# A delta-rule attention stage: base level from SBUF, work moved to GpSimd and ScalarE, a new order on VectorE

## The diff under test

The base level's matrix is taken from nA in SBUF with no product in TensorE; the sum of squares is partly added on GpSimd; the coefficients are multiplied into R on GpSimd, and T1 becomes a plain copy on ScalarE; the order of VectorE's list changes; the clears of US go to GpSimd; the filler products go; the splitting of MLP weights into high and low parts is spread over more steps. Core of the diff:

```diff
@@ gpsimd
+            if not I(n, 1):
+                for step in range(2):
+                    half = D >> step + 1
+                    pool.wait_ge(ksq_done, 3 * n - 1 + step)
+                    pool.tensor_tensor(ksq[:, :, 0:half], ksq[:, :, 0:half], ksq[:, :, half:2*half], ALU.add).then_inc(ksq_done, 1)
+        def weigh(m, b, h):
+            if h == 0: pool.wait_ge(lo_done[1], min(NCH, m + 2) * 2)
+            pool.wait_ge(r_done[h], m + 1)
+            pool.tensor_tensor(R[h][:], R[h][:], coef[:, b, units(h)].unsqueeze(2).to_broadcast([128, HP, D]), ALU.mult).then_inc(rs_done, 1)
+        for h in range(2):
+            pool.memset(US[h][:, 0], 0.0).then_inc(us_clear, 1)
         def body(n, b, rnd, par):
+            if not I(n, 1):
+                for h in range(2): weigh(n - 1, (b - 1) % NBUF, h)
+                if left(n, 1): values(n + 1, *at(b, rnd, 1))
             if left(n, 2): square(n + 2, *at(b, rnd, 2))
             if left(n, 1):
                 for h in range(2): low(n + 1, 1 - par, h)
             if left(n, 2):
+                pool.wait_ge(lo_done[1], n * 2 + 4)
+                coefs(pool, n + 2, at(b, rnd, 2)[0])
                 scales(n + 2, at(b, rnd, 2)[0])
-                values(n + 2, *at(b, rnd, 2))
@@ scalar
+        def solution(m, h):
+            act.wait_ge(c_mm[h], m + 1)
+            act.wait_ge(u_mm[h], m)
+            act.activation(T1[h][:], pa[h], ACT.Copy).then_inc(t1_done[h], 1)
@@ vector
         def start(n, h):
-            dve.wait_ge(b_mm[h], n + 1)
+            dve.wait_ge(a_done[h], n * 2 + 2)
-            dve.copy_predicated(V[h][:, 0], mask(0), whole(h)).then_inc(v0_done[h], 1)
+            dve.copy_predicated(T0[h][:], mask(0), nA[h][:]).then_inc(v0_done[h], 1)
             dve.wait_ge(v0_done[h], n + 1)
-            dve.transpose(T0[h][:], V[h][:, 0]).then_inc(t0_done, 1)
+            dve.transpose(V[h][:, 0], T0[h][:]).then_inc(t0_done, 1)
@@ vector, body
                     rhs(m, bm, h)
-                    scaled(m, bm, h)
                 grow(n, 0, h)
...
-            if more: matrix(n + 1, nb, 1, 0)
-            else: next(late)
             for h in range(2):
                 turn(n, 1, h)
                 grow(n, 2, h)
-            if more: matrix(n + 1, nb, 1, 1)
-            else: next(late)
-            if chain: state(m, bm, 0)
-            for h in range(2): grow(n, 3, h)
-            if chain: state(m, bm, 1)
+            for q in range(2):
+                if more: matrix(n + 1, nb, 1, q)
+                else: next(late)
+            for h in range(2):
+                grow(n, 3, h)
+                if chain: state(m, bm, h)
             if left(n, 2): square_sums(n + 2)
+            if more: start(n + 1, 0)
             for h in range(2): grow(n, 4, h)
-            if not chain:
-                for h in range(2):
-                    dve.memset(US[h][:, 0], 0.0).then_inc(us_clear, 1)
-                    dve.memset(US[h][GAP, 1:NBUF, 1], 0.0).then_inc(us_clear, 1)
-            if more:
-                for h in range(2): start(n + 1, h)
-            if left(n, 2): coefs(n + 2, at(b, rnd, 2)[0])
+            if more: start(n + 1, 1)
+            if left(n, 2): inverse(n + 2)
             for h in range(2): residue(n, h)
@@ tensor
-        pe.wait_ge(hl_clear, 1)
-        keep_on(vps[:, 0], 12)
-            if h == 0: keep_on(vps[:, 1], 4)
-                    if m == h == 0: keep_on(chn[0], 8)
                     chain_ks(m, bm, h)
-                    if m == h == 0: keep_on(chn[1], 10)
                     newton_c(m, h)
-            if not chain: keep_on(chn[0], 6)
-            if more: base(n + 1, 1 - par, 0)
-            if more: base(n + 1, 1 - par, 1)
             level_p(n, par, 2, 1)
+            level_t(n, 2, 0)
             if more: gram(n + 1, nb, nr, 1, 1)
-            for h in range(2): level_t(n, 2, h)
+            level_t(n, 2, 1)
@@ MLP, scalar and vector
+SPLIT = {0: 3, 2: 4, 4: 5, 5: 6, 6: 7, 7: 8}
-            if b == 0 and f + 3 < WPART - 1: weight_high(f + 3)
+            if b == 0 and f in SPLIT: weight_high(SPLIT[f])
@@ experts, tensor
-            if I(n, 1): keep_on(4)
+            if I(n, 1): keep_on(2)
```

More of the change, by code:

```diff
@@ L39, in const_table @@
     j = np.arange(C)[None]
-    cols = [j == i, -1.0 * (j < i), j > i]
-    for s in [1] + LEVELS:
+    cols = [j == i, -1.0 * (j < i), j > i, (i // 2 == j // 2) & (j < i)]
+    for s in LEVELS:
         cols.append((i // (2 * s) == j // (2 * s)) & (j % (2 * s) >= s) & (i % (2 * s) < s))
@@ L71, in mask @@
     def mask(l): return cst[:, (3+l)*C:(4+l)*C].bitcast(U32).unsqueeze(1).to_broadcast([128, HP, C])
-    eye16 = sb("eye16", [128, C], F16); nid16 = sb("nid16", [128, 128], F16)
+    nid16 = sb("nid16", [128, 128], F16)
     kvraw = place("kvraw", [128, NBUF, 2, NP, D], Map.XT); kraw = kvraw[:, :, 0]; vraw = kvraw[:, :, 1]; beta = sb("beta", [128, NBUF, NP])
@@ L97, in attention @@
     gp_mm = sem2("gp_mm"); bank_read = sem2("bank_read"); a_done = sem2("a_done"); cm_done = sem("cm_done"); hi_done = sem2("hi_done"); lo_done = sem2("lo_done")
-    b_mm = sem2("b_mm"); v0_done = sem2("v0_done"); t0_done = sem("t0_done"); turn_done = sem2("turn_done")
+    v0_done = sem2("v0_done"); t0_done = sem("t0_done"); turn_done = sem2("turn_done")
     p_mm = sem2("p_mm"); v_done = sem2("v_done"); tt_mm = sem2("tt_mm"); t_mm = sem2("t_mm"); tt_cp = sem2("tt_cp"); t_cp = sem2("t_cp")
     e_mm = sem2("e_mm"); e_cp = sem2("e_cp"); c_mm = sem2("c_mm"); t1_done = sem2("t1_done")
-    ks_mm = sem2("ks_mm"); r_done = sem2("r_done"); u_mm = sem2("u_mm"); u_cp = sem2("u_cp"); s_mm = sem2("s_mm"); s_done = sem2("s_done"); y_mm = sem2("y_mm");
+    ks_mm = sem2("ks_mm"); r_done = sem2("r_done"); rs_done = sem("rs_done"); u_mm = sem2("u_mm"); u_cp = sem2("u_cp"); s_mm = sem2("s_mm"); s_done = sem2("s_done"); y_mm = sem2("y_mm");
     y_out = sem2("y_out")
@@ L114, in whole, with coefs @@
     def whole(q): return wide[:, q].rearrange("p u k c -> p (u k) c")
+    def coefs(eng, n, b):
+        eng.wait_ge(scale_step, 3 * n + 2)
+        eng.tensor_tensor(brinv[:], kinv[:], beta[:, b], ALU.mult).then_inc(scale_step, 1)
+        eng.wait_ge(scale_step, 3 * n + 3)
+        eng.tensor_tensor(coef[:, b], kinv[:], brinv[:], ALU.mult).then_inc(coef_done, 1)
     def sync(sp, late):
@@ L219, in low @@
                 elif h == 1: pool.wait_ge(lo_done[0], n * 2 + 2)
-                elif left(n, 1): pool.wait_ge(ksq_done, n + 2)
+                elif left(n, 1): pool.wait_ge(ksq_done, 3 * n + 4)
                 else: pool.wait_ge(vn_done, n + 1)
                 pool.tensor_tensor(HL[h][par][rows[g], 1, :, g], nA[h][rows[g]], HL[h][par][rows[g], 0, :, g], ALU.subtract).then_inc(lo_done[h], 1)
+        def weigh(m, b, h):
+            if h == 0: pool.wait_ge(lo_done[1], min(NCH, m + 2) * 2)
+            pool.wait_ge(r_done[h], m + 1)
+            pool.tensor_tensor(R[h][:], R[h][:], coef[:, b, units(h)].unsqueeze(2).to_broadcast([128, HP, D]), ALU.mult).then_inc(rs_done, 1)
         for h in range(2): clear(h, 0)
@@ L229, in gpsimd @@
         for h in range(2): low(0, 0, h)
+        pool.wait_ge(lo_done[1], 2)
+        coefs(pool, 1, 1)
         scales(1, 1)
+        for h in range(2):
+            pool.memset(US[h][:, 0], 0.0).then_inc(us_clear, 1)
         values(0, 0, 0)
         values(1, 1, 0)
+        for h in range(2):
+            pool.memset(US[h][:, 1:NBUF, 1], 0.0).then_inc(us_clear, 1)
         def body(n, b, rnd, par):
+            if not I(n, 1):
+                for h in range(2): weigh(n - 1, (b - 1) % NBUF, h)
+                if left(n, 1): values(n + 1, *at(b, rnd, 1))
             if left(n, 2): square(n + 2, *at(b, rnd, 2))
@@ L237, in body @@
             if left(n, 2):
+                pool.wait_ge(lo_done[1], n * 2 + 4)
+                coefs(pool, n + 2, at(b, rnd, 2)[0])
                 scales(n + 2, at(b, rnd, 2)[0])
-                values(n + 2, *at(b, rnd, 2))
         iterations(pool, body)
-        pool.wait_ge(lo_done[1], NCH * 2)
+        next(late)
+        for h in range(2): weigh(NCH - 1, (NCH - 1) % NBUF, h)
     def scalar(act, late):
@@ L271, in scalar @@
         act.wait_ge(const_in, 16)
-        for l in range(NL - 1):
+        for h in range(2): preset(T0[h][:])
+        for l in range(1, NL - 1):
             for h in range(2): preset(V[h][:, l])
@@ L278, in scalar @@
         for h in range(2): preset(V[h][:, NL])
+        root(1)
         for h in range(2): preset(E[h][:])
-        root(1)
+        act.wait_ge(masks_in, 16)
+        act.activation(nid16[:], ident, ACT.Copy, scale=-1.0).then_inc(const16, 1)
         def body(n, b, rnd, par):
@@ L283, in body @@
             chain = not I(n, 1); more = left(n, 1)
+            for h in range(2):
+                if chain: solution(m, h)
             for h in range(2): tt_copy(n, 0, h)
@@ L297, in body @@
                 tt_copy(n, 3, h); t_copy(n, 3, h)
+            if left(n, 2): root(n + 2)
```

(77 more changed lines are left out.)

## The program it belongs to

```python
k_n = k / (norm(k) + 1e-6)                  # 4 x 8 heads, 768 steps, 48 wide
for t in range(768):
    y[t] = q[t] @ state
    state = state + beta[t] * outer(k_n[t], v[t] - k_n[t] @ state)
x = reshape(y)                              # 3072 x 384
x = (silu(rms(x) @ w_gate) * (rms(x) @ w_val)) @ w_out
for e in range(8):                          # each token goes to its best expert
    out[mask] = gate * sigmoid * (relu(x[mask] @ w1[e]) @ w2[e])
```

## Where the time went without the edit

| what | value |
| --- | --- |
| median of 3 runs | 1112.48 us (1110.83 to 1115.85) |
| the profiled execution's own time | 1107.77 us |
| its span | 1105.9 us |
| mean granted TensorE clock | 0.981 |
| TensorE matmul busy over the span | 1055.1 us (95%) |
| VectorE busy | 621.5 us (56%) |
| ScalarE busy | 406.0 us (37%) |
| GpSimd busy | 383.8 us (35%) |
| granted clock, 0 to 20 us and 20 to 42 us | 0.80 and 0.87 |
| two chunks, nA's first write at 105.13 and at 152.97 us | 47.84 us |
| `grow`'s predicated copy (L349), mean of one | 676 ns |

### Profiler output for the unedited kernel

How to read it: one execution, slowest core, us unless ns; L and a number is a source line. 1 busy time by engine, 2 the same in 40 slices (tenths; PEclk the granted TensorE clock), 3 DMA queues, 4 the chain that set the end, 5 groups by cost and what they waited for, 6 DMA issues and landing times.

```text
span 1105.9 us, 29208 instructions
## 1 busy us (share of the span) xinstructions
PE 1055.1 (95%) x12666; PEld 935.1 (85%) x12666; DVE 621.5 (56%) x1144; ACT 406.0 (37%) x680; POOL 383.8 (35%) x322
## 2 busy tenths in 40 slices
PE   7899999999899999999999999999989999999996
PEld 5688888888788788888888888887979999999995
DVE  7899998999765525426235235253524455444521
ACT  5456655555544422222213213222322333323310
POOL 7334433432221321431422422324333444344521
PEclk8999999999899999999999999999989999999998
DMA  7233333343325103000100000000044452344100
GB/s 200 60 76 84 90 83 78 88 101 100 103 74 154 57 15 143 22 8 29 29 30 8 22 29 1 1 29 1 22 167 124 161 160 90 94 140 164 53 16 28
DMA packets 41832, 81.14 MB, mean 73 GB/s; under 512 B 9455, under 2 KB 29695, under 8 KB 41688
## 3 DMA queue, kind: packets, MB, share of 16 engines
q1 hardware_dynamic: 36840, 68.62, 21.0%
q0 software_dynamic: 4864, 10.65, 3.5%
HBM read 65.07 MB, written 15.58 MB: 73 GB/s over the span
## 4 chain that ended last, share of the span: by engine, by line
PE 78%; DVE 13%; issue 4%; DMA 2%; POOL 1%; ACT 1%; SPq 0%; DVEq 0%; POOLq 0%
PE gps L1124 12%; PE vps L1124 12%; PE ops L1226 12%; PE vps L1237 11%; PE ops L1140 11%; DVE V L349 3%; PE vps L435 2%; PE ops L525 2%; DVE KQ L337 2%; PE gps L449 2%; PE ops L1161 2%; PE vps L439 2%; DVE T L354 2%; PE ops L508 1%; PE ops L435 1%
## 5 line engine op out<-in xcount | busy, mean ns | idle before, releaser
L830 POOL TENSOR_TENSOR hl<-hf,hh 128x512 fp32r<-128x512 f32 x62 | 81.0, 1306 | 267.2 <-ACT hh L908 267.2
L1124 PE MATMUL gps<-XT,WG 128*128 128x512 f32 x648 | 162.7, 395 | 1.6 <-POOL XT L819 1.6
L1124 PE MATMUL vps<-XT,WG 128*128 128x512 f32 x648 | 158.9, 390 | 0.2 <-DVE xt L957 0.2
L1124 PEld LDWEIGHTS vps<-XT,WG 128*128 128x128 f32 x648 | 121.5, 188 | 25.8 <-DVE hf L1050 0.6
L1124 PEld LDWEIGHTS gps<-XT,WG 128*128 128x128 f32 x648 | 119.5, 188 | 24.9 <-POOL XT L819 1.7
L1046 DVE TENSOR_TENSOR gs<-gps,sig 128x512 f32<-128x512 f32 x72 | 49.7, 690 | 149.7 <-ACT sig L901 149.6
L258 ACT ACTIVATE Tt<-vps 128x512 f16<-128x512 f32 x120 | 71.4, 596 | 125.3 <-PE vps L435 122.5
L1105 DVE SCALAR_TENSOR_TENSOR h2l<-vps,h2h 128x480 fp32r<-128x480 f32 x64 | 42.0, 656 | 110.9 <-ACT h2h L940 110.9
L1140 PE MATMUL ops<-WO,hh 128*128 128x400 f32 x480 | 97.8, 345 | 2.2 <-POOL hl L830 2.2
L1140 PEld LDWEIGHTS ops<-WO,hh 128*128 128x128 f32 x480 | 87.9, 188 | 8.0 <-POOL hl L830 3.6
L940 ACT ACTIVATE h2h<-vps 128x480 fp32r<-128x480 f32 x64 | 36.4, 569 | 154.3 <-PE vps L1237 154.2
(11 more groups left out here) (184 smaller groups left out, 2061.8 us busy)
## 6 DMA issues: line engine op xcount, KB each, us to landing
raw<-in_w_experts SPq DMA_DIRECT2D x32, 768.0 KB, 6.9
kvraw<-in_k SPq DMA_DIRECT2D x24, 192.0 KB, 2.4
kvraw<-in_v SPq DMA_DIRECT2D x24, 192.0 KB, 2.5
x<-Y SPq DMA_DIRECT2D x48, 96.0 KB, 2.3
xr<-x SPq DMA_DIRECT2D x24, 192.0 KB, 2.4
KQ<-in_k_feat SPq DMA_DIRECT2D x22, 192.0 KB, 3.1
KQ<-in_q_feat SPq DMA_DIRECT2D x22, 192.0 KB, 3.6
x<-yo SPq DMA_DIRECT2D x5, 768.0 KB, 3.5
```

What stands on the lines that cost most here:

```text
L830: pool.tensor_tensor(low(n), hf[:, f % 2], high(n), ALU.subtract).then_inc(hl_done, 1)
L1124: mm = pe.matmul(out, WG[:, f // 4, 2 * lo + which, k*512+(f%4)*128:k*512+(f%4+1)*128], X[:, par, k], start=(k == 0 and i == 0), stop=(k = ...
```

## Expected

In the twelve chunks TensorE (22.18 of 24.00 us) and VectorE (22.72) were both nearly full. Chunks 0 to 4 us, start 8 less 3, MLP splits under 1: 5 to 6 us below 1112.5, so 1106.5 us, range 1096 to 1116.

## Timing with the edit

Faster: a run takes 1.4% less time than it did.

The changed kernel took 1097.66 us in the median of its first 4 runs, the kernel before 1113.13 us (4 runs), a ratio of 0.986 with an interval of 0.983 to 0.989. Single runs of one kernel lie far apart: 31 runs of the kernel before went from 1101.6 to 1123.0 us. Measured once more beside 19 runs of the kernel before, the unaltered changed kernel took 1099.3 us (10 runs) and the kernel before 1110.4 us: 11.1 us less, ratio 0.991 (0.988 to 0.994). The profiled executions have spans of 1105.9 and 1096.2 us, 9.7 us apart. So some 10 to 11 us are the change's; the first four runs of the kernel before lay high.

What follows compares the result with a forecast made beforehand.

Steps and rivals of the forecast that it cites:

- the term of the sum for the chunks after the start: Eleven chunks after the start: the base product's gain eaten by a new wait, leaving about 0 to 4 us.
- a new wait of 0.8 us a chunk: TensorE ahead of the last level's product, behind VectorE's new order of about 5.4 us: about 0.8 us.
- the 0.7 us of the base product: TensorE's list in each chunk: base product leaves, 0.41 us for each half, some 0.7 us a chunk when pipelined.
- taking work off the path at the start: Start: US clears, fillers and the two first base products; some 8 us leave the path, 3 us come back.
- a clock that rises later: Start, TensorE: without fillers its clock may come up later, put at 3 us back.
- VectorE's shorter list: Each chunk: VectorE loses the scaling, two small products and most of the sum of squares, about 2.3 us.
- The MLP splits: MLP stage: moving the weight splits was held to be worth under 1 us.
- GpSimd had room in a steady chunk: Chunks: GpSimd, busy 9.13 of 24.00 us, takes some 3.5 us more and has room for it.
- The warned way to the other side: Last-level wait 1.4 us, clock low through second chunk: about 1119 us; no own chance, slower overall 0.13.

## Afterwards

### Why the prediction was right in direction and wrong in size

The forecast was 5 to 6 us less; the first comparison gave 15.5 us less, the longer one 11.1, the profiled pair 9.7. All of them lie inside the stated range of 1096 to 1116 us. The direction and the main cause held, the size was off by about two. The step that failed is the term of the sum for the chunks after the start. It stood at about nothing, because a new wait of 0.8 us a chunk was to eat the 0.7 us of the base product that leaves TensorE; the traces show 4.8 us less there.

**Main cause: the start, as forecast.** The prediction put a net 5 us on taking work off the path at the start: VectorE's four clears of the state US, and TensorE's filler products, whose result nobody reads. The third chunk began 5.3 us earlier, more than half of the profiled pair's 9.7. With the clears alone put back on VectorE in the changed kernel it began 5.5 us later and the kernel took 1105.7 us instead of 1097.7 to 1099.3; with the fillers alone put back it began 3.2 us later and the kernel took 1101.4 us. The two overlap and don't add: in the kernel before, with both moved and nothing else, the third chunk began 3.1 us earlier than in the one trace of the kernel before and 5.8 us earlier than in another trace with the old start.

**The start's sum came out, its terms did not.** Some 8 us were to leave the path, and 3 us, a size taken from no row, were to come back through a clock that rises later. In the kernel before TensorE's list shows this:

```profile
39.45 0.63 PE L485 MATMUL vps<-Tt,HL 128*128 128x64 f16 x16
41.79 1.90 PE L530 MATMUL ops<-HL 128*128 128x512 f16 x8 [1.72 <-DVE US L418]
43.62 1.14 PE L499 MATMUL ops<-US,KQ 48*64 48x48 f32 x32
```

The clears last 3.4 us (4.3 with the gaps between them), but TensorE had work of the first chunk until 40.1 us and waited only 1.72 us for them. The fillers cost 1.8 us (41.79 to 43.62) and 2.3 us (44.69 to 46.95) more. So 5.8 us left the path there, and the first chunk itself ended 0.4 us later (40.5 against 40.1 us), although other fillers and the two first base products had left it as well. That 5.8 less 0.4 is close to 8 less 3 is in part luck.

**The later clock is there.** The 128x64 products last 0.61 us in the changed kernel until about 36 us, where the kernel before had 0.41 us from 22.9 to 31 us and 0.61 us again at 33 us. But the second chunk's first write came only 0.6 us later (24.93 against 24.30 us). With the fillers put back into the changed kernel, the six in the first chunk (2.7 us on the path) paid for themselves, as the chunk ended 0.4 us earlier with them; the eighteen behind it took 4.0 us and gave 0.4 us back. That these products run at half of full speed is seen from their length, while the window over that stretch shows a granted clock of 1.00. The window from 12 to 37 us, and three groups of eight such products, all of the changed kernel:

```profile
12.00:37.00 25.00, 19.06 (x362) 16.70 (x358) 20.64 (x42) 14.68 (x28) 22.43 (x23) 1.00 0.65 153
```

```profile
29.04 0.61 PE L458 MATMUL vps<-Tt,HL 128*128 128x64 f16 x8 [0.31 <-ACT Tt L284]
...
46.04 0.41 PE L458 MATMUL vps<-Tt,HL 128*128 128x64 f16 x8
...
297.98 0.61 PE L458 MATMUL vps<-Tt,HL 128*128 128x64 f16 x8
```

The group at 297.98 us stands where the granted clock falls to 0.50 (window from 298 to 304 us), and has the length of the one at 29.04 us. The Trainium skill, "TensorE: Matmul & The Clock Gate", section "Part 1: The HAM clock gate", says that the clock starts at 1.2 GHz and that activity raises it to 2.4, and that the trace's clock events have been seen to be unreliable. The trace agrees on both: the lengths fall from 0.61 to 0.41 us later on, and the granted clock of the window contradicts the lengths in it.

**The steady chunk: both terms were too large.** The prediction named a new wait of about 0.8 us ahead of the last level, because on VectorE both state updates and one half's base copy now stand ahead of that level's copy. It is there, 0.78 us. It was to eat the whole 0.7 us of the base product. It didn't: a clean chunk, one of the recurring length, fell from 23.86 to 23.57 us. TensorE's busy time fell by 0.98 us and its idle time rose by 0.69 us. With the base products put back into the changed kernel, unread, a clean chunk took 23.91 us, and the nine chunks from the third to the twelfth took 217.4 us instead of 214.0 to 214.5; with one half's base copy moved behind the last level's copies the wait fell to 0.3 us and the nine chunks took 211.4 us. So the product is worth 0.36 us where 0.7 stood in the sum, and the wait costs 0.3 us where 0.8 stood: each was charged at the full length of its rows. These two would nearly cancel still. The other 0.2 us of a chunk's 0.29 come from the rest of the change, VectorE's shorter list (1.6 us less, 2.3 forecast) among it, which no run takes apart. Of the 0.98 us of busy time the base product explains 0.42, by the run that put it back (22.16 against 21.74 us; clean chunks of the changed kernel's form go from 21.5 to 21.9); what the rest is stays open, since moving the last quarter's key products back to their old place changed no clean chunk (23.55 us).

**Irregular chunks.** From the third to the twelfth chunk the gain was 4.8 us, of which nine clean differences of 0.3 us make 2.7. The other 2.1 us are chunks longer than the clean one, 4.7 us in all before and 2.6 us after. They fall on other chunks in every trace. TensorE's waits that the profile calls "issue" come to 4.8 us in this stretch in both kernels, so they alone don't explain the difference, and what causes it stays open.

**The MLP splits were sized too small.** Spreading the splitting of the MLP's weights over more steps was forecast at under 1 us and brought 2 us in the traces: its stretch fell from 444.2 to 442.2 us. TensorE had waited 2.2 us for GpSimd's low halves between 345 and 400 us, and with the splits moved alone it waits for nothing there. The prediction used no row of that stretch.

**End of the heads: +2.6 us, not forecast.** The way from the twelfth chunk to the MLP's first product took 63.5 us instead of 60.9. Half of it comes with the change: TensorE waits longer for GpSimd's low halves of the MLP's first input (XT). Its waits from 285 to 345 us, first of the kernel before, then of the changed one:

```profile
PE gps L1124 <- POOL XT L819: 1.6, 1, 1.6
```

```profile
PE gps L1127 <- POOL XT L823: 2.9, 1, 2.9
```

In the changed kernel GpSimd's list has the last chunk's R ahead of them, which it now multiplies by the coefficients:

```profile
317.27 1.70 POOL L238 TENSOR_TENSOR R<-R,coef 128x384 f32<-128x384 f32 x2 [22.05 <-DVE R L397]
318.93 1.95 POOL L823 TENSOR_TENSOR XT<-xt,XT 128x384 fp32r<-128x384 f32 x2
```

The wait is 2.9 us in all seven traces that have R's multiplication on GpSimd and 1.6 us in the three that don't; that this order is its cause is read from the rows, as no run changed it alone. GpSimd had room in a steady chunk, as forecast, and none here. The other 1.3 us may be TensorE's clock, which from 300 to 335 us was granted at 0.85 after and 0.92 before; no run shows it alone. In other kernels the way took 68.0 us at 0.61 and up to 69.8 us at 0.71. The profiled run of the kernel before was a lucky one: at 1107.8 us it is 2.6 us under the median of 1110.4.

**Why 15.5 and not 10.** Over 31 runs of the kernel before the time went from 1101.6 to 1123.0 us, with a correlation of -0.82 to the mean granted clock, about 9 us for 0.01 of it. The first comparison's interval, 0.983 to 0.989, is some 3 us to either side, and its four runs of the kernel before had a median 2.9 us above that of those 31. So some 4 of the 15.5 us are luck of the draw.

The warned way to the other side, a wait of 1.4 us and a low clock through the second chunk, didn't come: the wait was 0.78 us, and from 37 us on the 64x64 products last 0.44 us instead of 0.63.

### What to carry to other kernels

Look for work done once, at the start, on the path: four clears of 0.7 to 1.0 us, put back alone, cost 5.5 us, while 1.6 us less of VectorE's work in every chunk, together with its new order, brought nothing as long as TensorE had its base products. Size such a term by what the waiting engine lacks, not by the rows' length: TensorE waited 1.72 us for clears that last 3.4. When an order puts work ahead of what another engine waits for, the wait can be forecast from the two lists, but its price is only what the waiting engine doesn't win back within the loop; put the one thing back and read the period. Work moved to an engine with room in the loop can still be late where the loop ends: GpSimd's multiplication of R stood ahead of the next stage's first input. And before a difference of 1% is explained, see how far single runs of one kernel lie apart and what they go with.

### What the runs showed of the hardware

The end of the heads, about 290 to 325 us, is where TensorE's clock is unsteady from run to run. Windows of the changed kernel, in 6 us steps:

```profile
286.00:292.00 6.00, 5.25 (x178) 4.80 (x174) 4.50 (x10) 5.48 (x9) 3.65 (x2) 1.00 0.62 188
292.00:298.00 6.00, 6.00 (x94) 5.72 (x94) 5.65 (x9) 2.11 (x5) 3.22 (x1) 0.60 0.58 185
298.00:304.00 6.00, 6.00 (x48) 5.96 (x48) 4.20 (x10) 0.00 (x0) 0.00 (x0) 0.50 0.19 72
```

TensorE has no gap in the second and third row and still is granted 0.60 and 0.50, that is 1.2 GHz of 2.4 in the third; in the first row it had stood idle 0.75 of 6 us. In the kernel before five such steps, from 286 to 316 us, show 0.72, 1.00, 0.72, 1.00 and 0.72. Also, products with 48x64 and with 64x64 weights can run interleaved and at one time: with the last quarter's key products at their old place in the changed kernel, groups of the one began at 123.01 us (0.76 us long) and of the other at 123.51 us. The Trainium skill, "TensorEngine Tiling (Array Packing)", section "Key Properties", says that different tiles can load weights and multiply in parallel; the trace agrees.
